# Four orders of work moved around the first MLP's start and the second MLP's step 1

**Profile.** One profiled execution on the slowest core, in us unless ns is written; L12 is line 12 of the kernel. 1 busy time (PEld: TensorE's weight loads), 2 busy tenths in 40 slices (PEclk: granted clock), 3 DMA queues, 4 the chain that ended last, 5 costly groups with the idle time before them and its releaser, 6 DMA issues.

```text
span 583.4 us, 9300 instructions
## 1 busy us (share of the span) xinstructions
PE 573.4 (98%) x3415; PEld 488.6 (84%) x3415; DVE 363.4 (62%) x561; ACT 362.0 (62%) x644; POOL 263.3 (45%) x220
## 2 busy tenths in 40 slices
PE   7998999999999999999999999999999999999997
PEld 6886788888898999889999788888888888888886
DVE  4878576464647657877576867655555455555544
ACT  3545232443545455556455888887787877787874
POOL 0045787576000000000001677787677776676773
PEclk9999899999999999999999999999999999999999
DMA  9998556665899988567562920000100000100001
GB/s 184 224 234 177 199 216 235 227 261 243 328 319 308 347 311 294 207 212 264 197 239 88 367 103 1 1 1 0 72 0 1 1 0 0 73 1 2 0 1 72
DMA packets 70696, 87.59 MB, mean 150 GB/s; under 512 B 42112, under 2 KB 58752, under 8 KB 67584
## 3 DMA queue, kind: packets, MB, share of 16 engines
q1 hardware_dynamic: 58032, 83.92, 43.5%
q10 hardware_dynamic: 12624, 3.15, 3.0%
HBM read 62.42 MB, written 24.64 MB: 149 GB/s over the span
## 4 chain that ended last, share of the span: by engine, by line
PE 95%; DMA 2%; DVE 2%; ACT 1%; issue 0%; SPq 0%; ACTq 0%; DVEq 0%
PE bank L1229 22%; PE bank L1116 15%; PE bank L1117 15%; PE bank L1118 15%; PE bank L1162 14%; PE bank L1139 7%; PE bank L1063 2%; PE bank L1103 2%; PE bank L1052 2%; DMA raw_k<-in_k 1%; DMA raw_q<-in_q 1%; PE bank L1075 1%; PE bank L1095 1%; PE bank L1248 1%; DVE wsum L715 0%
## 5 line engine op out<-in xcount | busy, mean ns | idle before, releaser
L1014 POOL TENSOR_TENSOR upper<-upper,hsq 128x512 f32<-128x512 f32 x48 | 62.1, 1294 | 217.1 <-ACT upper L609 217.1
L1116 PE MATMUL bank<-x_hi,w_in 128*128 128x512 f32 (+1 forms) x384 | 150.9, 393 | 2.7 <-DVE x_lo L696 2.2
L1117 PE MATMUL bank<-x_lo,w_in 128*128 128x512 f32 (+1 forms) x384 | 150.3, 391 | 0.0
L1118 PE MATMUL bank<-x_hi,w_in 128*128 128x512 f32 (+1 forms) x384 | 150.1, 391 | 0.0
L1229 PE MATMUL bank<-w_out,g_hi 128*128 128x512 f32 x376 | 115.7, 389 | 0.0
L886 DVE SCALAR_TENSOR_TENSOR bank<-bank,guess 128x512 f32<-128x512 f32 (+1 forms) x48 | 33.0, 688 | 97.0 <-ACT guess L626 97.0
L1116 PEld LDWEIGHTS bank<-x_hi,w_in 128*128 128x128 f32 x384 | 72.6, 189 | 17.9 <-DVE x_lo L696 2.4
L1118 PEld LDWEIGHTS bank<-x_hi,w_in 128*128 128x128 f32 x384 | 72.4, 188 | 15.5
L1117 PEld LDWEIGHTS bank<-x_lo,w_in 128*128 128x128 f32 x384 | 72.7, 189 | 13.8
L1229 PEld LDWEIGHTS bank<-w_out,g_hi 128*128 128x128 f32 x376 | 70.6, 188 | 14.6
L1026 POOL TENSOR_TENSOR g_lo<-g,g_hi 128x512 fp32r<-128x512 f32 x47 | 63.5, 1351 | 28.1 <-ACT g_hi L572 28.1
(11 more groups left out here) (114 smaller groups left out, 915.1 us busy)
## 6 DMA issues: line engine op xcount, KB each, us to landing
wc_even<-kept_combinations SPq DMA_DIRECT2D x8, 1792.0 KB, 8.0
wc_odd<-kept_combinations SPq DMA_DIRECT2D x8, 1792.0 KB, 7.3
staged<-in_moe_w_in SPq DMA_DIRECT2D x32, 256.0 KB, 3.3
staged<-in_moe_w_out SPq DMA_DIRECT2D x32, 256.0 KB, 4.7
kept_combinations<-wc_even SPq DMA_DIRECT2D x4, 1792.0 KB, 7.3
kept_combinations<-wc_odd SPq DMA_DIRECT2D x4, 1792.0 KB, 6.7
kept_w<-w_out SPq DMA_DIRECT2D x13, 512.0 KB, 4.3
w_out<-kept_w SPq DMA_DIRECT2D x13, 512.0 KB, 5.3
```

The costliest lines, as they stand in the source:

```text
L1014: pool.tensor_tensor(upper[:, f % 2, :], upper[:, f % 2, :], hsq[:, :], ALU.mult).then_inc(p_half, 1)
L1116: nc.tensor.matmul(ps, hi, xh, start=kc == 0, stop=False)
L1117: nc.tensor.matmul(ps, hi, xl, start=False, stop=False)
L1118: last = nc.tensor.matmul(ps, lo, xh, start=False, stop=kc == KC - 1)
```

**Starting point.**

| | before |
|---|---|
| time, median of 3 runs | 585.14 us (585.08 to 585.29) |
| the profiled execution, its own time | 585.13 us |
| its span in the trace | 583.4 us |
| PE busy | 573.4 us, 98% |
| DVE, ACT, POOL busy | 62%, 62%, 45% |
| chain that ended last, share of PE | 95% |

**Reference program.**

```python
# attention: decaying linear attention, 2 batches x 8 heads x 768 tokens, head size 64
state = gamma[None, :, None, None] * state + np.einsum('bhd,bhe->bhde', k[:, :, t], v[:, :, t])
y[:, :, t] = scale * np.einsum('bhd,bhde->bhe', q[:, :, t], state)
x = np.ascontiguousarray(attn_out.transpose(0, 2, 1, 3)).reshape(B * S, H * D)   # 1536 x 512
# first MLP: 512 -> 2048 -> 512
h = x @ w_in
g = np.maximum(h, 0.0) + alpha * np.minimum(h, 0.0)
x = (g @ w_out).astype(np.float32)
# second MLP: 512 -> 2048 -> 512
h = x @ w_in
P = a[0] + a[1] * h + a[2] * h2 + a[3] * h3
Q = 1.0 + np.abs(b[0]) * np.abs(h) + np.abs(b[1]) * h2
return ((P / (Q + 1e-06)) @ w_out).astype(np.float32)
```

**Patch.** The sums of w_out's first two blocks (`w_sums(0)`) go behind the last unit's mask on VectorE, and their high parts (`w_sums_hi(0)`) behind the last y on ScalarE. TensorE makes the first product of the first MLP (`l1_first(0)`) behind the last scores, ahead of its wait for x_lo of the last but one unit. It no longer waits there for that unit's x_lo, but for that of the unit before, which holds the last tokens that this product reads. GpSimd makes the splits of w_in after two of each five `wc_lo` in place of after all five. In step 1 of the second MLP `num` comes before the rounding of g of step 0.

```diff
--- before.py
+++ after.py
@@ -473,8 +473,7 @@
                     load_k(u + 4)
                 if u == UNITS - 3:
                     w_raw_hi(0)
-                if u == UNITS - 2:
-                    w_sums_hi(0)
+            w_sums_hi(0)
 
             act.wait_ge(consts_loaded, 48)
             act.wait_ge(one_made, 1)
@@ -612,13 +611,16 @@
                     act.wait_ge(copied, 4 * (TILES - 1))
                 nc.scalar.activation(staged[:, 0, :] if first else babs[:, :], ps, ACT.Abs, scale=b_sb[:, 0:1]
                                      ).then_inc(babs_made, 1)
+                second = isinstance(n, int) and n == 1
                 if first:
                     start_sums(TILES - 1, 0, 2)
                     act.wait_ge(gc_lo_ready, 4 * GP)
-                else:
+                elif not second:
                     g_round(n - 1, f - 1)
                 nc.scalar.activation(num[:, f % 2, :], ps, ACT.Identity, scale=a_sb[:, 1:2],
                                      bias=a_sb[:, 0:1]).then_inc(h_read, 1)
+                if second:
+                    g_round(0, 0)
                 act.wait_ge(q_made, n + 1)
                 nc.scalar.activation(guess[:, :], staged[:, 1, :] if first else den[:, :], ACT.Ln, bias=one_eps[:, 0:1]
                                      ).then_inc(logged, 1)
@@ -740,7 +742,7 @@
                     mask_scores(u + 1, (u + 1) % 2)
                 if u + 3 < UNITS:
                     scale_again(u + 3, (u + 3) // 2, (u + 3) % 2)
-                if u == UNITS - 3:
+                if u == UNITS - 2:
                     w_sums(0)
 
             def leaky(n):
@@ -1003,10 +1005,12 @@
             for s in range(BESIDE):
                 split(s)
             for p in range(NP):
-                for i in range(5):
-                    wc_lo(p, i)
+                wc_lo(p, 0)
+                wc_lo(p, 1)
                 for s in beside(p):
                     split(s)
+                for i in range(2, 5):
+                    wc_lo(p, i)
 
             def cubic_times(m, f):
 
@@ -1175,9 +1179,7 @@
 
             for u in range(UNITS):
                 if u == UNITS - 1:
-
                     pe.wait_ge(state_copied, UNITS - 2)
-                    l1_first(0)
                 outputs(u, u % 2)
                 if u == 0:
                     scores(1, 1)
@@ -1190,6 +1192,9 @@
                 if u == UNITS - 1:
                     l1_first(1)
                 else:
+                    if u == UNITS - 2:
+                        pe.wait_ge(x_lo_ready, UNITS - 2)
+                        l1_first(0)
                     pe.wait_ge(x_lo_ready, u + 1)
 
             l1_first(2)
```

**Forecast.** The prediction took TensorE to set the end, busy almost without a gap from the first MLP on. Its terms: 585.1 - 2.5 (attention's end) - 0.5 (second MLP, step 1) = 582.1 us, range 580.7 to 584.0.

**Effect.** New time over old: 1.040, so slower.

The kernel got slower: 608.43 us (607.65 to 609.96) against 585.18 us, a ratio of 1.040 (95% interval 1.0376 to 1.0425). The profiled execution took 609.19 us, its span is 607.5 us.

What follows compares the result with a forecast made beforehand.

Steps and rivals of the forecast that it cites:

- some 4 us later in each round: First MLP rounds: GpSimd's low parts end some 4 us later, against VectorE's sums of the next round, where slack is small.
- may cost a few tenths: GpSimd's later low parts against VectorE's sums of the next round: a possible cost of a few tenths of a us.
- the worst case: Strongest way to a slower end: slow clock back (+1.7 us), low parts costing two rounds 1.5 us each; 586.8 us, slower 0.04.
- a new wait of 1.4 us at attention's end: After the second product TensorE waits 1.4 us for the first one's bank, released near 64.8; slow clock feared, +1.7 us.
- 2.5 forecast: Attention's end: wait and slow clock removed, 3.9 us in all; part comes back through the bank's release, 2.5 us remain.
- the eleven matmuls: Behind the wait at attention's end, at clock 0.57 for 3.98 us: time of about six at full clock, loss some 1.7 us.
- a gain of 0.5 us as forecast: Step 1 of the second MLP: moving g's rounding behind `num` takes 0.5 us away, and g_lo still comes in time.
- the prediction's first term: Attention's end: TensorE's 2.16 us wait for x_lo, behind VectorE's three sums of w_out, and the slow clock go; 2.5 us remain.

**Why the prediction was wrong.**

**The main cause.** The kernel became 23 us slower because GpSimd's splits of w_in now stand ahead of the last three of each five low parts of w_out. From split 11 on ScalarE makes a split's high part, and for splits 12, 14 and 15 GpSimd waits 7.7 to 12.7 us for it, with low parts behind it that others need. TensorE comes to wait for them three times, 6.1, 6.1 and 7.1 us, and runs slowly behind each wait. With that order put back alone, the changed kernel took 582.9 us; with that order as the only change, the kernel before took 611.3 us in place of 584.3 us on the same chip.

**The step that failed.** The prediction said of this part that GpSimd's low parts end "some 4 us later in each round" and that this "may cost a few tenths", with 1.5 us in each of two rounds as the worst case. It saw the right path (low parts, VectorE's sums, the freeing of the bank, TensorE) and priced it by the work of two splits, 3.8 us. That holds for splits up to 10, whose high parts GpSimd makes itself: TensorE has no wait in their rounds. For the later ones the price is a wait for another engine. Before the change this wait was there too, up to 4.9 us long, and cost nothing, because the low parts that mattered had been made ahead of it. The change put urgent work behind a wait that had been harmless. With the high parts of splits 11 to 15 moved to GpSimd, the new order kept and GpSimd given more to do, the time was 582.3 us, which excludes the splits' own length as the cause.

**Why the wait is so long.** In ScalarE's order the high part of split 12 follows the rounding of the next block of w_out, and that waits for TensorE to have used the buffer. So TensorE's second product releases ScalarE, ScalarE releases GpSimd, GpSimd VectorE, and VectorE TensorE: 11.5 us, against 5.4 us of matmuls that TensorE has left. The rest, 6.1 us, is the wait; the same happens in the next round (6.1 us) and once more (7.1 us). This loop is read from the chain of waits; ScalarE's order was not changed by itself to test it. The Trainium skill, TensorE: Matmul & The Clock Gate, section "Architectural detail: the array is 16× 32×32, not 1× 128×128", says that ScalarE, VectorE and GpSimd take their instructions strictly in order; the traces agree, for GpSimd stood idle 7.7 us before split 12 although the next three low parts had their inputs since 92.0 us.

**The slow clock.** The prediction feared it behind a new wait of 1.4 us at attention's end. There the wait was 0.96 us and the clock stayed at 1.00. It came behind the waits of 6 to 7 us: granted clock 0.50 to 0.51 for 5.2 us each time, where a product takes 2.7 us at full clock, 7.5 us in all.

**What was right, and against what.** The wait of 2.16 us at attention's end and the slow clock behind it went. Measured from VectorE's last scaling of k (start 51.51 before, 50.88 after), the third product starts 13.26 us later (at 64.14) in place of 15.97 (at 67.48), a gain of 2.7 us against 2.5 forecast. But that gain belongs to the execution that the forecast was read from. In the trace of the kernel before with only `num` moved, where attention's end is as before, the wait there was 1.09 us, the clock stayed full, and the third product started 13.31 us later (50.85 to 64.16), as early as after the change. One reading of the slow clock was off as well: the eleven matmuls took the time of about seventeen at full clock (one each 0.23 us), not of six, which makes the loss 1.5 us in place of 1.7.

In step 1 of the second MLP the step from one product's last matmul to the next one's first fell from 0.88 to 0.36 us, a gain of 0.5 us as forecast. The sum of all terms against the profiled execution before is -2.7 - 0.5 + 19.3 + 7.5 = +23.6 us; measured was +23.25 us.

**What stays open.** Whether the gains show in the time was not settled: without the new order the kernel stood at 0.998 of the kernel before, interval 0.9957 to 1.0002, on a chip where the latter alone spread over 5.6 us. What the executions suggest is that the change gains where it keeps the clock from falling. The kernel before fell below a granted clock of 0.999 in 13 of 29 executions; without the new order the changed kernel did so in one of 10, and the other nine, 582.1 to 583.2 us, are no faster than the kernel before at full clock (median 582.5 us). No run tested this reading.

**What to carry to other kernels.**

When work moves ahead on an in-order engine, price it not by its durations but by what each of its instructions waits for, and look at every round whose code takes another branch: a wait that cost nothing at the tail of a round costs in full once urgent work stands behind it. Follow the chain of releases on until it reaches the bottleneck engine; if it also began there, the loop's length has to fit into the work that this engine has left between the two ends. A bundle of small changes is best taken one at a time, since here one part lost 27 us and hid whatever the others gave. And a wait that is to be removed is best read from several executions, since its length, and the slow clock behind it, may not be in all of them.

**What the runs showed of the hardware.**

VectorE's sum of 256 columns from two tiles in the on-chip memory SBUF took 0.41 or 0.42 us in all six traces where GpSimd had no operation under way when it began. It took 0.83 or 0.84 us beside one of GpSimd's operations with one input, and 1.48 to 1.52 us beside one with two. The Trainium skill, SBUF — State Buffer, section "Who interferes with whom", says that a VectorE instruction with two SBUF inputs contends with a GpSimd instruction that reads SBUF; these durations agree.

This bears on the long waits: the first two sums of a round took 0.94 us when GpSimd was idle (88.66 to 89.60 in the changed kernel), but 3.0 us in front of TensorE's first long wait (106.23 to 109.23), beside GpSimd's low parts of the next round. So, as an estimate from these times, about 2 us of that wait of 6.1 us came from this. It bears on the prediction's first term too: where the second sum took 0.42 us, in the kernel before with only `num` moved, TensorE's wait at attention's end was 1.09 us, and the matmuls behind it ran at full clock, 0.39 us each. In the execution that the prediction was read from, that sum took 1.50 us and the wait was 2.16 us.
